# One pyramid level of a chunked linear-attention and two-MLP kernel taken from TensorE to VectorE and GpSimd for half of the batches

## What was changed

For j = 0 of each pair, from the second tile on, the level of blocks of two tokens leaves the tree's TensorE path: no score product, no masked copy. Its three kinds of entries (distances 1, 2 and 3 inside groups of four tokens) are formed with tokens on the partitions. Distance 1 inside a group joins the neighbour term through more rows of `k_prev` and `v_prev`; distances 2 and 3 each get a decay-scaled copy of k from GpSimd (`scale_far_k2`, `scale_far_k3`) and a product, a sum and a multiplication by v on VectorE, spread over seven slots (`far_step`). The level of 32-token blocks is copied into `A` by ScalarE, in two rectangles, for all batches. The buffers of the new operands lie in `x1s`, and the MLP's output goes to DRAM from `xn` instead. Two more slots of the first tile hold idle products.

```diff
@@ load_k_prev ... load_far_v (sync engine)
+                if far(a, b % 2):
+                    load_second_rows(k_prev, k, b, a, k_prev2_in)
...
+            def load_far_w(b, a):
+                sp.wait_ge(far_zeroed, 1)
+                after(sp, far_k_scaled, a - 1, B, b)
+                sp.dma_start(far_w[2:P:4, :, :], every_fourth(w, b, a, 1)).then_inc(far_w_in, 16)
+                sp.dma_start(far_w[3:P:4, :, :], every_fourth(w, b, a, 2)).then_inc(far_w_in, 16)
+                sp.dma_start(far_w2[3:P:4, :, :], every_fourth(w, b, a, 1)).then_inc(far_w_in, 16)
...
+                if far(a):
+                    b0, b1 = batches
+                    load_far_w(b0, a)
+                    load_far_k2(b0, a)
+                    load_far_v(b0, a, 2)
+                    load_far_k3(b0, a)
+                    if duo == 0:
+                        store_pass(a - 1)
+                    load_far_v(b0, a, 3)
                 load_k_prev(batches[1], a, waits[batches[1]][2])
@@ scores (TensorE)
-                if level == 0:
+                lowest = 2 if far(a, j) else 1
+                if level < lowest:
                     return
...
+                elif level == LEVELS - 1:
+                    after(pe, wide_taken, a, 2 * B, 2 * (2 * duo + j) + 2)
@@ ScalarE
+            def take_wide_scores(a, duo, j):
+                h = T // 4
+                after(act, scores_done, a, SCORES, score(duo, LEVELS - 2, j) + 1)
...
+                for left in (0, 2 * h):
+                    nc.scalar.activation(A[left:left + h, j, :, :, left + h:left + 2 * h].rearrange("p q o h -> p (q o) h"),
+                                         ps_sc[left:left + h, j, :].rearrange("p (g n h) -> p g n h", n=2, h=h)[:, :, left // (2 * h), :],
+                                         ACT.Copy).then_inc(wide_taken, 1)
@@ VectorE
-                if level in (0, LEVELS - 1):
+                if level in (0, LEVELS - 2, LEVELS - 1):
+                    return
+                if level == 1 and far(a, j):
...
                     return
...
+                if far(a, j):
+                    after(dve, v_prev2_in, a - 1, 16 * DUOS, 16 * (duo + 1))
+                    times_sums(prod_prev[:, :, :], v_prev[j][:, :, :], diag_prev[:, :]).then_inc(prev_term, 1)
+                    after(dve, prev_term, a, B, b + 1)
+                    tt(xn_heads(b), xn_heads(b), prod_prev[:, :, :], ALU.add).then_inc(prev_added, 1)
+                    return
...
+            def far_step(a, duo, i):
...
+                b = 2 * duo
+                distance = 2 if i < 3 else 3
+                nth = far_nth(duo, distance)
+                k_far = far_k2 if distance == 2 else prod[0][:, :, :]
+                if i in (0, 3):
...
+                    after(dve, far_k_scaled, a - 1, B, nth)
...
+                    tt(prod_prev[:, :, :], rL[0][:, :, :], k_far, ALU.mult).then_inc(far_prod, 1)
+                elif i in (1, 4):
...
+                    nc.vector.tensor_reduce(diag_prev[:, :], prod_prev[:, :, :], axis=AX.X, op=ALU.add
+                                            ).then_inc(far_summed, 1)
+                elif i == 2:
...
+                    after(dve, x1_stored, a, 16)
+                    times_sums(xn_heads(b), far_v, diag_prev[:, :]).then_inc(far_term, 1)
+                elif i == 5:
...
+                    times_sums(prod_prev[:, :, :], far_v, diag_prev[:, :]).then_inc(far_term, 1)
+                elif i == 6:
+                    after(dve, far_term, a - 1, B, nth)
+                    tt(xn_heads(b), xn_heads(b), prod_prev[:, :, :], ALU.add).then_inc(far_added, 1)
...
                     slot(2 * level)
+                    far_step(a, duo, 2 * level - FAR_SLOT)
...
                     slot(2 * level + 1)
+                    far_step(a, duo, 2 * level + 1 - FAR_SLOT)
@@ GpSimd
+            def scale_far_k2(a, duo, j):
...
+                tt(far_k2, far_k2, far_w, ALU.mult).then_inc(far_k_scaled, 1)
+
+            def scale_far_k3(a, duo, j):
+                b = 2 * duo + j
+                tt(far_w2, far_w2, far_w, ALU.mult).then_inc(far_w_joined, 1)
+                after(pool, far_w_joined, a - 1, DUOS, duo + 1)
+                after(pool, far_k3_in, a - 1, 16 * DUOS, 16 * (duo + 1))
+                tt(prod[j][:, :, :], prod[j][:, :, :], far_w2, ALU.mult).then_inc(far_k_scaled, 1)
...
+                    elif far(a) and level in (0, 2):
+                        (scale_far_k2, scale_far_k3)[level // 2](a, duo, 0)
```

More of the change, by code:

```diff
@@ L43, with rwkv_moe_kernel @@
 PAD = 64
-def rwkv_moe_kernel(nc, rc, kc, wc, r, k, v, u, g_w1, v_w1, o_w1, rms_g, w1, w2, w3, o_w2, out):
+def rwkv_moe_kernel(nc, rc, kc, wc, r, k, v, w, u, g_w1, v_w1, o_w1, rms_g, w1, w2, w3, o_w2, out):
     B, TILES, _, _, PAIRS, _ = rc.shape
@@ L57, in rwkv_moe_kernel @@
     SCORES = DUOS * (LEVELS - 1) * 2
-    MASKED_SCORES = DUOS * (LEVELS - 2) * 2
+    MASKED_SCORES = DUOS * (LEVELS - 3) * 2
     PASSES = TILES + 1
@@ L162, in rwkv_moe_kernel @@
         rkp_done = sem("rkp_done")
+        k_prev2_in = sem("k_prev2_in")
+        v_prev2_in = sem("v_prev2_in")
+        prev_added = sem("prev_added")
+        far_zeroed = sem("far_zeroed")
+        far_w_in = sem("far_w_in")
+        far_k2_in = sem("far_k2_in")
+        far_k3_in = sem("far_k3_in")
+        far_v_in = sem("far_v_in")
+        far_w_joined = sem("far_w_joined")
+        far_k_scaled = sem("far_k_scaled")
+        far_prod = sem("far_prod")
+        far_summed = sem("far_summed")
+        far_term = sem("far_term")
+        far_added = sem("far_added")
         prev_term = sem("prev_term")
@@ L182, in rwkv_moe_kernel @@
         masked_taken = sem("masked_taken")
+        wide_taken = sem("wide_taken")
         top_taken = sem("top_taken")
@@ L234, in masked, with far, far_nth @@
         def masked(duo, level, j):
-            return (duo * (LEVELS - 2) + level - 1) * 2 + j
+            return (duo * (LEVELS - 3) + level - 1) * 2 + j
         def first_tile(a):
             return isinstance(a, int) and a == 0
+        def far(a, j=0):
+            return not first_tile(a) and j == 0
+        def far_nth(duo, distance):
+            return 2 * duo + distance - 1
         def last_tile(a):
@@ L302, in rwkv_moe_kernel @@
         LO_SLOTS = [5, 7, 9]
+        IDLE_SLOTS = (10, 11)
         LATE_PARTS = [1, 3, 5, 7, 9, 11, 13, 19, 25, 31]
@@ L307, in rwkv_moe_kernel @@
         x1s2 = x1s[:, :, :].rearrange("p a n -> p (a n)")
+        far_w, far_w2, far_k2, far_v = [x1s2[:, i * DM:(i + 1) * DM].rearrange("p (h d) -> p h d", d=D) for i in range(4)]
+        FAR_ROWS = (slice(2, P), slice(3, P))
         stage = [x1s2[:, 0:PIECE], x1s2[:, PIECE:2 * PIECE],
@@ L346, in rwkv_moe_kernel @@
         NEIGHBOURS_AT = (4, 5)
+        FAR_SLOT = 2
         TAIL_AT = 2 * LEVELS
@@ L391, in load_waits @@
                 waits = [[(a - 1) * B + b + 1, a * B + b - 1, a * B + b] for b in range(B)]
-                if not isinstance(a, int):
-                    waits = [[sp.snap(n) for n in ns] for ns in waits]
                 return waits
@@ L411, in load_rk_tokens @@
                 after(sp, rkp_done, free)
+                if far(a, b % 2):
+                    after(sp, far_prod, a - 1, B, b)
                 load(rL, r)
@@ L426, in load_k_prev, with every_fourth, load_second_rows, load_far @@
                 sp.dma_start(k_prev[1:P:2, :, :], even_tokens(k, b, a)).then_inc(k_prev_in, 16)
+                if far(a, b % 2):
+                    load_second_rows(k_prev, k, b, a, k_prev2_in)
+            def every_fourth(src, b, a, first):
+                return src[b, bass.ds(a * T, T), :, :].rearrange("(n four) h d -> four n h d", four=4)[first]
+            def load_second_rows(dst, src, b, a, loaded):
+                sp.dma_start(dst[2:P:4, :, :], every_fourth(src, b, a, 1)).then_inc(loaded, 16)
+            def load_far_w(b, a):
[4 more added lines that the diff above has]
+                sp.dma_start(far_w2[3:P:4, :, :], every_fourth(w, b, a, 1)).then_inc(far_w_in, 16)
+            def load_far(dst, src, b, a, distance, loaded):
+                sp.dma_start(dst[distance:P, :, :], src[b, a * T:(a + 1) * T - distance, :, :]).then_inc(loaded, 16)
+            def load_far_k2(b, a):
+                after(sp, far_prod, a - 1, B, b - 1)
+                load_far(far_k2, k, b, a, 2, far_k2_in)
+            def load_far_k3(b, a):
+                after(sp, own_added, a, B, b - 1)
+                load_far(prod[b % 2], k, b, a, 3, far_k3_in)
+            def load_far_v(b, a, distance):
+                after(sp, far_term, a - 1, B, far_nth(b // 2, distance) - 1)
+                load_far(far_v, v, b, a, distance, far_v_in)
             def load_duo(waits, duo, a):
@@ L446, in load_duo, with store_pass @@
                     load_v_prev(b, a)
-                load_k_prev(batches[1], a, waits[batches[1]][2])
-            def store_x1(m, copied):
-                after(sp, x1_copied, copied)
```

(134 more changed lines are left out.)

## What the kernel has to compute

```python
for t in range(S):                       # r, k, v, w: 4 batches x 8 heads x 768 tokens x 48
    cur = einsum('bhd,bhe->bhde', u[None] * kt, vt)
    y[:, :, t] = einsum('bhd,bhde->bhe', rt, state + cur)
    state = wt[..., None] * state + einsum('bhd,bhe->bhde', kt, vt)
x = y as (3072 tokens, 384)
x = (silu(rmsnorm(x) @ w_gate) * (rmsnorm(x) @ w_val)) @ w_out          # 384 -> 1536 -> 384
out = max(x @ w1, x @ w2, x @ w3) @ w_out2                              # 384 -> 768 -> 384
```

## Baseline

| what | value |
|---|---|
| median of three runs | 1008.45 us (1003.85 to 1008.64) |
| profiled execution: its time | 1003.8 us |
| profiled execution: its span | 1002.1 us |
| TensorE matmul busy | 984.1 us, 98% |
| TensorE weight load busy | 854.2 us, 85% |
| VectorE busy | 555.9 us, 55% |
| ScalarE busy | 277.3 us, 28% |
| GpSimd busy | 410.4 us, 41% |
| mean granted TensorE clock | 0.998 |

### One profiled run, no edit

The page is one execution under the profiler, slowest core; times in us unless marked ns, Lnnn a source line. Parts: engine busy times, 40 slices in busy tenths (PEclk is TensorE's granted clock), DMA queues, the critical chain, the costliest instruction groups (busy, mean ns, idle before and its releaser), DMA issues.

```text
span 1002.1 us, 15487 instructions
## 1 busy us (share of the span) xinstructions
PE 984.1 (98%) x5624; PEld 854.2 (85%) x5624; DVE 555.9 (55%) x897; ACT 277.3 (28%) x539; POOL 410.4 (41%) x410
## 2 busy tenths in 40 slices
PE   7899999999999999999999999999999999999998
PEld 5799999988888888888888888888888888888887
DVE  6886889776767777676757666233331212122221
ACT  3533232332141313332141313333321212121211
POOL 8644567464545465464545554222121111111111
PEclk9999999999999999999999999999999999999999
DMA  7634032122120403022120400212201010101000
GB/s 225 203 92 145 16 115 72 58 94 65 46 81 11 136 13 104 24 94 65 49 79 5 154 1 6 95 63 79 79 10 53 22 42 21 42 21 42 24 7 31
DMA packets 35361, 64.75 MB, mean 65 GB/s; under 512 B 4833, under 2 KB 19553, under 8 KB 35297
## 3 DMA queue, kind: packets, MB, share of 16 engines
q1 hardware_dynamic: 29104, 51.59, 16.0%
q10 hardware_dynamic: 6192, 12.32, 4.0%
HBM read 54.46 MB, written 9.44 MB: 64 GB/s over the span
## 4 chain that ended last, share of the span: by engine, by line
PE 93%; DVE 2%; DMA 2%; issue 1%; POOL 1%; ACT 1%; ACTq 0%; DVEq 0%; POOLq 0%; SPq 0%
PE ps_gv L518 12%; PE ps_gv L520 12%; PE ps_gv L519 12%; PE ps_sc L537 11%; PE ps_acc L518 8%; PE ps_acc L520 8%; PE ps_acc L519 8%; PE ps_desk L563 4%; PE ps_sc L520 3%; PE ps_sc L519 3%; PE ps_sc L518 3%; PE ps_desk L558 2%; PE ps_sc L588 1%; PE ps_sc L579 1%; PE ps_desk L520 1%
## 5 line engine op out<-in xcount | busy, mean ns | idle before, releaser
L1321 POOL TENSOR_TENSOR kT<-kT,wT 128x256 f32<-128x256 f32 x164 | 172.3, 1051 | 144.0 <-PE ps_sc L537 108.0
L537 PEld LDWEIGHTS ps_sc<-rB,kT 128*96 128x96 f32 (+4 forms) x1152 | 143.1, 178 | 18.5 <-DVE rB L1066 5.3
L537 PE MATMUL ps_sc<-rB,kT 128*96 128x128 f32 (+4 forms) x1152 | 151.2, 275 | 7.0 <-DVE A L1090 3.7
L1420 POOL TENSOR_TENSOR h_lo<-h2f,h_hi 128x512 fp32r<-128x512 f32 x36 | 46.3, 1286 | 245.9 <-ACT h_hi L1014 245.9
L1294 POOL TENSOR_TENSOR h_lo<-act_h,h_hi 128x512 fp32r<-128x512 f32 (+1 forms) x83 | 100.5, 1211 | 99.5 <-ACT h_hi L812 96.1
L1066 DVE TENSOR_TENSOR rB<-rB,wT 128x512 f32<-128x512 f32 x144 | 115.1, 806 | 44.0 <-PE ps_sc L537 40.2
L1038 DVE TENSOR_TENSOR act_h<-act_h,ps_gv 128x512 f32<-128x512 f32 (+1 forms) x84 | 51.2, 609 | 107.0 <-PE ps_gv L520 104.2
L1090 DVE COPY_PREDICATED A<-mask,ps_sc 126x512 f32<-126x512 uint8 (+4 forms) x120 | 100.1, 834 | 0.0
L808 ACT ACTIVATE act_h<-ps_gv 128x512 f32<-128x512 f32 (+1 forms) x84 | 45.0, 536 | 190.8 <-PE ps_gv L520 190.2
L812 ACT ACTIVATE h_hi<-act_h 128x512 fp32r<-128x512 f32 (+1 forms) x84 | 48.0, 571 | 179.5 <-DVE act_h L1038 179.3
L518 PE MATMUL ps_acc<-h_hi,wo_hi 128*128 128x512 f32 (+1 forms) x252 | 96.0, 381 | 1.6 <-POOL h_lo L1294 1.4
(11 more groups left out here) (159 smaller groups left out, 1885.7 us busy)
## 6 DMA issues: line engine op xcount, KB each, us to landing
kT<-in_k_channels SPq DMA_DIRECT2D x24, 256.0 KB, 3.7
wT<-in_w_channels SPq DMA_DIRECT2D x24, 256.0 KB, 4.2
rB<-in_r_channels SPq DMA_DIRECT2D x44, 128.0 KB, 2.7
kL<-in_k_tokens SPq DMA_DIRECT2D x24, 192.0 KB, 2.4
rL<-in_r_tokens SPq DMA_DIRECT2D x24, 192.0 KB, 2.5
vL<-in_v_tokens SPq DMA_DIRECT2D x24, 192.0 KB, 2.4
x_scratch<-x1s SPq DMA_DIRECT2D x6, 768.0 KB, 4.3
xn<-x_scratch SPq DMA_DIRECT2D x6, 768.0 KB, 4.4
```

What stands on the lines that cost most here:

```text
L537: last = mm(ps_sc[lefts, j, q * T:(q + 1) * T], kT[2 * duo + j][:, q, lefts], rights, start=True, stop=True)
L1321: tt(half(kT[b][:, :, :], h, 0), half(kT[b][:, :, :], h, 0), block_decay(b, h, 1), ALU.mult).then_inc(k_scaled, 1)
L1420: tt(h2_lo[:, f, :], h2f[:, f % 2, :], h2_hi[:, f, :].bitcast(F32), ALU.subtract).then_inc(h2_lo_done, 1)
```

## Forecast, written ahead of the run

The prediction took TensorE to bound the kernel where the change acts. From the median of 1008.45 us, less 10.3 us of removed score products and plus 2 us for late rescales, it forecast 1000 us, range 992 to 1007 us.

## On the chip

Slower: a run takes 1.2% more time than it did.

The changed kernel took 1017.0 us (median of 4 runs, 1016.75 to 1018.67) against 1008.55 us for the kernel before in the same comparison: a ratio of 1.0117, 95% interval 1.009 to 1.0145. It is slower, and the predicted range ended at 1007 us. The kernel before scatters more than its successors (25 later runs took 1003.3 to 1009.3 us, those above 1006 us at a mean granted clock of 0.992 to 0.995 and the others at 0.996 to 1.000; its profiled execution is one of the short ones, 1003.8 us), so the traces are compared tile by tile and not by the totals alone. The changed kernel's profiled execution took 1016.93 us, with a span of 1015.2 us; VectorE is busy for 584.0 us in it (555.9 before) and TensorE for 983.6 us (984.1 before), although the score products fell from 1152 records to 1072.

A forecast was written before the change was run, and what follows sets the result against it.

The forecast's parts named there:

- TensorE bounds the kernel, so removed matmul time comes off the end: From 320 to 380 us TensorE is busy for all 60 us; removed matmul time comes off one for one.
- The removed products are worth 10.3 us: Second-level score products of ten batches in five tiles: 80 records at 0.129 us each, 10.3 us of TensorE time.
- The added work hides, with 2 us lost in all: VectorE's net 2.3 to 5.0 us more per pair fits its 17.4 us idle in 60; late rescales lose 2 us.
- GpSimd's three products: Per pair GpSimd gets three products, near 3.7 us at 1.22 us each, which was expected to fit.
- The strongest way to the other side: VectorE's densest levels: waiting for GpSimd's scaled k holds TensorE 2 us per pair, about 1018 us; slower by over 0.5%: 0.12.
- The price of the added operations: VectorE's eight added 128x384 operations per pair take 0.63 to 0.98 us each, 5.0 to 7.8 us.

## Afterwards

### Why the prediction was wrong

The forecast was a gain of 10.3 us of TensorE time, less 2 us, to 1000 us; the kernel took 1017.0 us, against 1008.55 us before.

**TensorE bounds the kernel, so removed matmul time comes off the end.** This was true of the stretch it was read from, 320 to 380 us, and before the change of the third to the sixth tile, where TensorE was busy throughout. In the second tile it held only as long as no other engine got more to do. There the first MLP works on 256 tokens per part instead of 512, the tile lasts 80.6 us instead of 112.7, and while TensorE was busy for 77.5 us of it, VectorE was already busy for 72.1 us, 89%. VectorE waited there only 1.0 us for score products, against 9.0 us in the fourth tile. Two of the ten changed pairs lie in this tile.

**The removed products are worth 10.3 us.** Their records did go, 80 of them. With the added steps of VectorE one slot later, the removal brought 1.0 to 1.6 us in each of the four later tiles, in the fourth 112.68 to 111.08 us, against 2.06 us by the sum. The term was too large. It was taken from the busy time of a group of products, which counts the end of the last one, though the next product overlaps it. By the starts, a batch's group delays what follows by 0.91 us and not by 1.03 us, which makes about 1.8 us per tile. The rest of the difference stays open.

**The added work hides, with 2 us lost in all.** This is the step that failed. Its evidence, 17.4 us of VectorE idle in 60, came from a middle stretch and was carried to all five tiles. **The main cause of the slowdown is the second tile, which grew from 80.6 to 93.5 us because TensorE now waits there for VectorE, which had too little room for the added steps (8.5 us idle), and for GpSimd: 14.5 us in all, 3.1 us before.** With the change taken back in that tile alone, it took 79.7 us and the kernel 1002.3 us, 14.7 us less than the changed kernel. In the four later tiles the work did not hide either: 8.3 us of gain was forecast for them, and they gained 0.54 us together.

Of the 14.5 us that TensorE waits in the second tile, 9.1 us are for VectorE (1.3 us before) and 5.4 us for GpSimd (1.8 us before). The new 3.6 us of GpSimd's share have one source. GpSimd stands still for 5.8 us until the shifted k is loaded, and the scaling of `kT` that TensorE needs comes behind that in its queue. The prediction priced GpSimd's three products but no wait for their loads.

How VectorE's own time in the tile changed:

| kernel | second tile, us | VectorE busy | VectorE idle |
|---|---|---|---|
| before | 80.61 | 72.09 | 8.52 |
| side changes alone (ScalarE copy, other store buffer, idle products) | 79.76 | 70.72 | 9.04 |
| changed | 93.47 | 79.83 | 13.64 |
| last four added steps one slot later | 91.51 | 78.86 | 12.65 |
| added products not waiting for the scaled k | 90.50 | 81.21 | 9.29 |
| added VectorE work cut to one head of eight | 88.13 | 74.76 | 13.37 |

Against the side changes alone, the changed kernel's tile is 13.7 us longer: 9.1 us more of VectorE's busy time (0.9 us of it a clearing of `A` that only the first changed tile does) and 4.6 us more of its idle time. This split says where VectorE's time went, not what each part cost. The two runs that changed one part each say more: without VectorE's wait for the scaled k the tile is 3.0 us shorter, and with the added work cut to one head of eight 5.3 us. The parts are not independent: with the wait gone other operations stretch, and with the work cut the wait grows (6.2 to 6.9 us). The 3.6 us that TensorE waits behind GpSimd's load stayed in both runs. No run made that load earlier or took GpSimd's three added products away, so what the tile would take without them is not known.

**The strongest way to the other side** was told as added steps in VectorE's densest levels, with the second product waiting for GpSimd's scaled k, 2 us in each of ten pairs, 1018 us. That the time is close, 1017.0 us, is mostly luck. The wait exists, 20.4 us in the ten pairs before the second product, but it wasn't the main cause. In the second tile taking all of VectorE's waits for the scaled k away brought 3.0 of the 12.9 us. In the four later tiles the mechanism did decide: they gained 0.54 us together as changed, and with the steps one slot later the fourth fell from 112.42 to 111.08 us, with the same operations on every engine. The same tile takes 111.1 us when the added work is cut to one head. So either less work or a later place is enough there.

**The price of the added operations**, 0.63 to 0.98 us each, was right on the average (0.78 us over the eight) but not for the first product, which took 1.38 us on the average of the ten pairs and up to 1.66 us. Those long ones lie in the later tiles; in the second tile it took 1.02 and 1.12 us.

With both corrections, the second tile left as it was and the four steps one slot later, the kernel took 997.2 us, a ratio of 0.9928 (0.99 to 0.9955). The side changes alone took 1002.5 us, so 5.2 us of this are due to the moved level itself. Of the 7.2 us between the span of its profiled execution (994.9 us) and the span before (1002.1 us), 5.5 us come from the four later tiles, 0.9 us from the second, where only the side changes act, and 0.8 us from ahead of it, where the runs differ by as much among themselves.

### What to carry to other kernels

Before work is moved from the bounding engine to another, read the slack of the other engine in each stage that the change touches. Here VectorE idled for 31.8 us in the fourth tile and 8.5 us in the one tile with half-size parts, and it waited 9.0 and 1.0 us for score products. Where the receiver has no slack, leave the work where it was. Where it has slack, place a step that needs a third engine's product late enough that the product is there; here one slot decided whether the fourth tile gained 0.3 us or 1.6 us. And look at what the third engine itself waits for: a load that comes late in its queue delays everything behind it, here TensorE by 3.6 us.

### What the runs showed of the hardware

An elementwise product of VectorE with both inputs in SBUF took very different times beside GpSimd. In the run without the wait for the scaled k, the same instruction on 128x384 took 0.55 us while GpSimd stood idle, and 1.36 us when it began while GpSimd was at work:

```profile
152.28 0.55 DVE L1239 TENSOR_TENSOR prod_prev<-rL,kL 128x384 f32<-128x384 f32 x1
...
161.25 1.36 DVE L1239 TENSOR_TENSOR prod_prev<-rL,kL 128x384 f32<-128x384 f32 x1
```

GpSimd's timeline around the second of them:

```profile
161.10 1.09 POOL L1498 TENSOR_TENSOR x1s<-x1s 128x384 f32<-128x384 f32 x1
162.27 1.22 POOL L1501 TENSOR_TENSOR prod<-prod,x1s 128x384 f32<-128x384 f32 x1
```

The second of VectorE's products ends at 162.61 us, after GpSimd's product from 161.10 us has ended. A masked copy that reads PSUM did not stretch: the one of the 124x512 form that began at 160.45 us, with GpSimd at work, took 0.71 us, and the form took 704 ns on the average in the kernel before and in the changed one. The Trainium skill's page "SBUF — State Buffer" (section "SBUF: two separate sides") says that GpSimd and a VectorE instruction with two SBUF inputs take turns on one pair of ports, each holding it for the whole instruction; these rows agree, with 0.55 us and 1.36 us. So the price of such a product in a plan depends on what GpSimd does at that moment; in the changed kernel the first added product took 1.02 to 1.66 us.
